# Where the zero products stand in an attention step of a fused attention and mixture-of-experts kernel

## The diff under test

Per step of the attention loop there were five zero products: one ahead of the transposes, two ahead of the scores, one ahead of the values and one in the middle of them. Now there are four: two ahead of the transposes and two ahead of the values. Nothing else differs.

```diff
                 if tile(i + 1):
                     pe.wait_ge(prob_ready, i + 2 + PRIMED)
                     pe.wait_ge(pT_ready, i + 1 + PRIMED)
-                    keep_warm(1, psT[:, 0, :])
+                    keep_warm(2, psT[:, 0, :])
                     for n, u, hd in units(i + 1):
                         t = pe.transpose(psT[0:SP, u // 4, u % 4 * P:(u % 4 + 1) * P],
                                          prob[:, (i + 1) % 2, n * SP:(n + 1) * SP], ident[:])
...
                         if i + 3 == first(b):
                             pe.wait_ge(kT_ready, 4 * b + 4 + PRIMED)
-                    keep_warm(2, psS[:, 1, :])
                     for n, u, hd in sorted(units(i + 3), key=lambda unit: unit[0] % 4):
...
                     pe.wait_ge(xa_ready, i + 1 + PRIMED)
                     pe.wait_ge(lgh_done, i + 1 + PRIMED)
-                    keep_warm(1, psO[:, 0, :])
+                    keep_warm(2, psO[:, 0, :])
                     pe.wait_ge(pT_ready, i + 2 + PRIMED)
...
                     for n, u, hd in units(i + 1):
-                        if u == 4:
-                            keep_warm(1, psO[:, 1, :])
                         for lo, hi, b in quarters(i + 1):
```

## What the kernel has to compute

```python
def _attn_ref(q, k, v) -> np.ndarray:
    B, H, S, D = q.shape            # 8, 8, 576, 64
    pool = 8
    Sp = S // pool                  # 72
    scale = 1.0 / np.sqrt(D)
    k_p = k.reshape(B, H, Sp, pool, D).mean(axis=3)
    v_p = v.reshape(B, H, Sp, pool, D).mean(axis=3)
    scores = scale * np.matmul(q, k_p.transpose(0, 1, 3, 2))
    scores = scores - np.max(scores, axis=-1, keepdims=True)
    attn = np.exp(scores)
    attn = attn / (np.sum(attn, axis=-1, keepdims=True) + 1e-09)
    return np.matmul(attn, v_p).astype(np.float32)

def reference(**kwargs):
    ...
    attn_out = _attn_ref(**attn_kwargs)
    B, H, S, D = attn_out.shape
    x = np.ascontiguousarray(attn_out.transpose(0, 2, 1, 3)).reshape(B * S, H * D)
    x = _moe_ref(x=x, **moe_kwargs)
    return _moe2_ref(x=x, **moe2_kwargs)
```

## Where the time went without the edit

| what | value |
| --- | --- |
| median of 3 runs | 1996.71 us (1995.63 to 1999.14) |
| profiled execution: its time, its span | 1986.52 us, 1984.5 us |
| mean granted clock of TensorE | 0.967 of full speed |
| TensorE busy over the span | 94% |
| attention, about 40 to 230 us: TensorE busy in 60 to 100 us | 40.0 of 40 us |
| a step at full clock (a group of values to the next, 155.69 to 160.75 us) | 5.06 us |
| a step behind a wait (116.00 to 124.34 us) | 8.3 us |

### Its profile

One profiled execution on the slowest core, in us unless ns is written; L12 is line 12 of the kernel. 1 busy time (PEld: TensorE's weight loads), 2 busy tenths in 40 slices (PEclk: granted clock), 3 DMA queues, 4 the chain that ended last, 5 costly groups with the idle time before them and its releaser, 6 DMA issues.

```text
span 1984.5 us, 40398 instructions
## 1 busy us (share of the span) xinstructions
PE 1863.9 (94%) x11639; PEld 1503.3 (76%) x11640; DVE 607.7 (31%) x1296; ACT 470.7 (24%) x812; POOL 897.2 (45%) x839
## 2 busy tenths in 40 slices
PE   7998757999999999999999999998699996999997
PEld 4766535888888888888888888865688885888886
DVE  4677694222222222222222222204422221222221
ACT  2544301222222222222222222222022221222221
POOL 3655525536282542725427272160267637616310
PEclk8999978999999999999999999999699998999999
DMA  8866812324252332523325242162033323313100
GB/s 172 223 168 182 290 42 64 85 63 106 41 128 39 86 87 39 129 41 85 85 39 125 40 111 52 22 208 79 17 98 122 105 78 113 117 41 96 44 32 7
DMA packets 100664, 183.49 MB, mean 92 GB/s; under 512 B 19260, under 2 KB 27452, under 8 KB 100608
## 3 DMA queue, kind: packets, MB, share of 16 engines
q1 hardware_dynamic: 67808, 105.09, 18.5%
q0 software_dynamic: 24672, 58.75, 14.3%
q10 hardware_dynamic: 8128, 18.88, 2.8%
HBM read 137.05 MB, written 51.12 MB: 95 GB/s over the span
## 4 chain that ended last, share of the span: by engine, by line
PE 89%; DVE 6%; issue 3%; DMA 1%; ACT 1%; POOL 0%; ACTq 0%; POOLq 0%; DVEq 0%
PE psS L1179 11%; PE psQ L1179 11%; PE psS L1181 11%; PE psQ L1181 11%; PE psS L1180 11%; PE psQ L1180 11%; PE psT L1206 5%; PE psX L1170 3%; PE psO L1139 2%; PE psT L1087 1%; PE psO L1046 1%; PE psS L1101 1%; PE psO L1243 1%; PE psS L1156 1%; DVE oh_hi L793 1%
## 5 line engine op out<-in xcount | busy, mean ns | idle before, releaser
L1179 PE MATMUL psS<-W,xh 128*128 x976 | 393.6, 403 | 22.4 <-POOL W L449 16.6
L1179 PE MATMUL psQ<-W,hh 128*128 x976 | 393.3, 403 | 3.6 <-DVE hl L942 3.6
L1181 PE MATMUL psS<-W,xl 128*128 x976 | 384.0, 393 | 0.0
L1180 PE MATMUL psS<-W,xh 128*128 x976 | 383.4, 393 | 0.0
L1181 PE MATMUL psQ<-W,hl 128*128 x976 | 382.8, 392 | 0.0
L1180 PE MATMUL psQ<-W,hh 128*128 x976 | 380.9, 390 | 0.0
L507 POOL DMA_INDIRECT x<-y,scol x79 | 126.0, 1595 | 511.0 <-issue 259.5
L942 DVE TENSOR_TENSOR hl<-psT,hh 128x512 fp32r<-128x512 f32 x244 | 157.2, 686 | 633.4 <-ACT hh L656 633.4
L449 POOL TENSOR_TENSOR W<-raw,W 128x512 f32 x256 | 329.5, 1297 | 0.0
L642 ACT ACTIVATE y<-psQ,w_all 128x512 f32<-128x512 f32 x122 | 83.9, 688 | 616.6 <-PE psQ L1181 616.6
L1179 PEld LDWEIGHTS psS<-W,xh 128*128 128x128 f32 x976 | 185.3, 190 | 58.8 <-issue 23.9
(11 more groups left out here) (182 smaller groups left out, 1893.7 us busy)
## 6 DMA issues: line engine op xcount, KB each, us to landing
raw<-in_moe_w_dram SPq DMA_DIRECT2D x256, 256.0 KB, 2.7
kraw<-in_k_dram SPq DMA_DIRECT2D x8, 1152.0 KB
vraw<-in_v_dram SPq DMA_DIRECT2D x8, 1152.0 KB
x<-zeros SPq DMA_DIRECT2D x36, 256.0 KB, 3.1
x2t<-x ACTq DMA_DIRECT2D x36, 256.0 KB, 4.1
qb<-in_q_dram SPq DMA_DIRECT2D x8, 1024.0 KB, 10.5
x<-xa ACTq DMA_DIRECT2D x16, 512.0 KB, 4.3
xg<-x,gcol POOLq DMA_INDIRECT x122, 4.1
```

The source lines that it names most:

```text
L1179: pe.matmul(o, a, hi, start=(c == 0), stop=False)
L1180: pe.matmul(o, a, lo, start=False, stop=False)
L1181: last = pe.matmul(o, b_, hi, start=False, stop=(c == count - 1))
```

## On the chip

New time over old: 0.9906, so faster.

The kernel after the change took 1979.87 us, the median of 5 runs (1971.94 to 1984.07). The kernel before took 1999.14 us in the same comparison (5 runs, 1995.63 to 2002.62). The ratio is 0.9906 with a 95% interval of 0.988 to 0.9932, so the change saves about 19 us, between 13.6 and 24. The two profiled executions lie 14.6 us apart, 1986.52 and 1971.94 us.

What follows compares the result with a forecast made beforehand. TensorE's own instructions were taken to bound the attention stage. Steps 0.32 us shorter give 10 to 11 us, less 1 us for the key waits: 1996.7 - 9.7 = 1987 us, range 1979 to 1999 us.

Steps and rivals of the forecast that it cites:

- What bounds the stage: Attention stage: TensorE is almost never idle, so a step of about 5.1 us lasts as long as its own instructions.
- The price of the product inside the values: Attention step, zero product amid the values: taking it out saves the 0.32 us of its own row.
- The two ahead of the scores: Attention step: taking out these two zero products saves 0.43 us; one more at each of two other places costs about 0.21.
- Steps times gain: Attention stage: 0.32 us a step over 36 steps, less about three at the ends, gives 10 to 11 us.
- The wait for the keys: Two places where TensorE waits for pooled keys, 8.2 us in all: 1 us taken off the gain.
- the key waits vanish: Faster case at the two places where TensorE waits for pooled keys: time about 1980 us.
- The clock: Stretches behind key waits: clock may return later, two more slow steps at three places add 19 us, about 2006; slower 0.16.

## Review

### Why the prediction was right, and which of its terms were off

The main cause of the measured 19 us (1999.14 to 1979.87 us) is that TensorE's attention step became 0.48 us shorter, and that comes from taking out the zero product (a filler product of zeros, 128x512) in the middle of the values; the other moves change nothing. With that one alone taken out of the kernel before, the step fell from 4.85 to 4.38 us; put back into the changed kernel alone, it rose to 4.85 us again. In a collision VectorE's key additions run into GpSimd's sum of the values and are held up, and TensorE waits for the keys. With collisions shut out in both kernels, by a wait that lets GpSimd begin its sum only behind VectorE's additions, the change was worth 12.6 us (1972.89 to 1960.29 us). The other 6 us or so fit fewer collisions in the changed kernel, but no run shows it.

The time came out inside the forecast range, 0.9 us above its lower end, while the gain was twice the one forecast, 19 us against 9.7.

**What bounds the stage: right.** The prediction took TensorE's own instructions for the length of a step, and a zero product as paid in full. A fifth one outside the groups costs 0.21 us of step (three together 0.75 us, two 0.54). The stages behind attention kept their length: 1731.3 us of span before and 1730.1 after.

**The price of the product inside the values: too small.** The prediction priced it at the 0.32 us that its own row showed, so that the step shrank by 0.75 - 0.43 = 0.32 us. It was worth 0.48: the 32 products of the values took 0.72 + 0.72 us in halves and 1.28 to 1.29 us in one run, so 0.15 us more were hidden in the rows of its neighbours. The price of the interruption alone is 0.26 us of the step: that is what moving the product out of the values without changing the count measured, 4.59 against 4.85 us. The values use 64 columns of the array at a time and the zero product all 128. The Trainium skill, page "TensorEngine Tiling (Array Packing)", section Key Properties, says that changing the tiling mode drains TensorE; the 0.26 us agree with it, though no run here parts the change of mode from other costs of an interruption, such as the product's own weight load of 0.1 us.

**The two ahead of the scores: right.** They were priced at 0.43 us, and at the same in the places that they moved to, ahead of the transposes and ahead of the values. With the inside product put back, the step was the same as before to the hundredth. They did not interrupt the scores before, as they stood between the transposes and the scores.

**Steps times gain: nearly right by two errors.** The prediction had 10 to 11 us from 0.32 us a step. 35 distances at 0.48 us make 16.8 us, and with collisions shut out 12.6 were measured. That these lie close is luck: the step's gain was priced too low, and what it gives back at other places was left out. A shorter step lays bare waits for GpSimd's sum of the values, 3.9 us in the changed kernel's profile and none before, and the clock falls behind them.

**The wait for the keys: wrong sign.** The prediction took 1 us off for the places where TensorE waits for the pooled keys. The profiled runs have one such wait in place of two (8.2 us before, 4.9 after). Its cause, VectorE's additions running into GpSimd's sum, was named, but not that it varies from run to run, and with it the kernel before, by up to 18 us. How much of the 19 us it gives is known only loosely: the changed kernel with the inside product put back has the step of before and was still 5.8 us faster, with an interval of 0.6 to 11, and 19 less 12.6 is 6. Part of it can be scatter, as the kernel before had medians of 1998.87 and 1992.32 us in two sets of runs. The size was off as well: the prediction had 1980 us for the changed kernel if the key waits vanish, and with them gone it took 1960.29. A collision costs the slow steps behind the wait too, 7 to 10 us in all. Why the collisions became rarer wasn't isolated; one profile per kernel (two before, one after, three with the product put back) is too few to count them.

**The clock: the rival came in small, at other places.** The prediction's strongest way to slower was two more slow steps behind each of three key waits, 2006 us, though its rows showed two such waits. That did not happen: with four zero products the granted clock was 0.50 and 0.66 of full speed in the two stretches of 6 us behind the one long wait and full again in the next. But it also fell to 0.50 for about 3 us behind each of the two new waits for GpSimd's sum (2.5 and 1.4 us long), an estimated 4 us in all beyond the waits. The number of zero products does not settle this alone: with five, the inside one moved ahead of the values, the clock stayed full behind a wait of 1.9 us and fell to 0.50 behind one of 1.7 us in the same profile. The mean granted clock was 0.967 before and 0.966 after. What fewer than four would do wasn't tried.

The forecast of 1987 us was 7 us above the measured 1980. The two terms that were off, the price of the inside product and the sign of the key wait, both point that way, and the waits that the shorter step laid bare, with the slower clock behind them, took part of it back. The kernel before came out at 1999.14 us, 2.4 above the median that the forecast started from.

### What to carry to other kernels

Price an instruction between two halves of a group by the whole group with and without it, not by its own row: here 0.32 us in the row were 0.48 in the step. If filler work is needed, put it where one kind of product ends and the next begins; 0.21 us outside stood against 0.48 inside. Where the runs of a kernel scatter by 1%, look for two engines that meet by chance: one wait that ordered GpSimd's sum behind VectorE's additions was worth as much as the change itself (21 us in the kernel before), and took most of the scatter with it (from 18 to 2.4 us).

### What the runs showed of the hardware

Two additions of VectorE with both inputs in SBUF, 72x512 f32 each, took 1.29 us together with GpSimd idle. They took 7.63 to 7.77 us when GpSimd's sum of 72x2048 began 0.03 to 1.2 us ahead of them and its sum of 72x1024 followed, and 5.61 us when the first of these sums began 0.03 to 0.3 us behind them. Once, in the changed kernel with the inside product put back, VectorE's addition ahead of the two was caught as well: 5.22 us in place of 1.21. GpSimd's first sum took 4.5 us alone and up to 5.5 beside VectorE. By these times VectorE is not slowed in proportion but held until GpSimd's operation ends, and its second addition is held by GpSimd's second. The Trainium skill, page "SBUF — State Buffer", section Who interferes with whom, says that a VectorE instruction with two SBUF inputs contends with a GpSimd instruction that reads SBUF, and that the one that comes second blocks fully; the traces here agree, with 163.08 + 7.64 = 170.72 us as the end of VectorE's pair and 167.50 + 2.67 = 170.17 as that of GpSimd's. What I had not expected is how far it reaches: a collision that holds VectorE for 6.3 us leaves TensorE idle about 5 us, the clock then falls to 0.50 of full speed, 1.2 GHz, and the step of 10 to 14 us and its successor cost 7 to 10 us in all. Much shorter idle stretches did the same to the clock: between 40 and 100 us it fell to 0.50 behind single waits of 1.4 to 2.5 us in six of the eight profiles, and stayed full behind others of 0.9 to 1.9 us.
